# Loading and splitting a shared weight inside the first expert's steps instead of beside the first threshold search

**Trace summary.** One profiled execution on the slowest core, in us unless ns is written; L12 is line 12 of the kernel. 1 busy time (PEld: TensorE's weight loads), 2 busy tenths in 40 slices (PEclk: granted clock), 3 DMA queues, 4 the chain that ended last, 5 costly groups with the idle time before them and its releaser, 6 DMA issues.

```text
span 901.5 us, 18301 instructions
## 1 busy us (share of the span) xinstructions
PE 828.9 (92%) x6752; PEld 785.4 (87%) x6752; DVE 602.3 (67%) x1111; ACT 352.8 (39%) x765; POOL 270.1 (30%) x311
## 2 busy tenths in 40 slices
PE   5999999221999999999999999999999999999996
PEld 4999999111999999999999899999999998999995
DVE  7999996578667567756875577567567756873210
ACT  3777776112233423442343235223423442343332
POOL 3443343252014402430342034114402430342133
PEclk9999999555999999999999999999999999999999
DMA  7566661124002201220121012002201210121000
GB/s 279 192 227 210 224 222 57 65 88 143 25 1 84 101 9 47 73 73 0 47 96 49 0 70 96 26 0 87 98 7 47 73 73 0 47 96 50 1 1 27
DMA packets 22407, 70.03 MB, mean 78 GB/s; under 512 B 3040, under 2 KB 9312, under 8 KB 22368
## 3 DMA queue, kind: packets, MB, share of 16 engines
q1 hardware_dynamic: 19296, 60.06, 18.9%
q0 software_dynamic: 3072, 9.44, 3.2%
HBM read 60.05 MB, written 9.44 MB: 77 GB/s over the span
## 4 chain that ended last, share of the span: by engine, by line
PE 73%; DVE 5%; issue 2%; POOL 1%; ACT 1%; DMA 0%; POOLq 0%; DVEq 0%; ACTq 0%
PE ps L922 67%; PE ps L887 4%; DVE at_q L683 1%; PE ps L916 1%; PE ps L893 1%; DVE yT_lo L841 1%; PE ps L907 0%; ACT yT_hi L628 0%; DVE cuts L680 0%; DVE low L695 0%; DVE at_q L771 0%; DMA rows<-x_rows,gather_ids 0%; POOL act_lo L582 0%; POOL out L594 0%; PE ps L899 0%
## 5 line engine op out<-in xcount | busy, mean ns | idle before, releaser
L582 POOL TENSOR_TENSOR act_lo<-gate,act_hi 128x384 fp32r<-128x384 f32 x128 | 134.2, 1051 | 427.3 <-ACT act_hi L640 427.2
L635 ACT ACTIVATE gate<-ps,three 128x384 f32<-128x384 f32 x128 | 74.5, 582 | 239.3 <-PE ps L922 238.1
L922 PE MATMUL ps<-yT_hi,w_in_hi 128*128 128x384 f32 x384 | 132.0, 344 | 1.8 <-DVE yT_lo L841 1.8
L922 PE MATMUL ps<-w_out_hi,act_hi 128*128 128x384 f32 x384 | 131.1, 341 | 1.2 <-POOL act_lo L582 1.2
L922 PE MATMUL ps<-w_out_hi,act_lo 128*128 128x384 f32 x384 | 129.5, 337 | 0.0
L922 PE MATMUL ps<-yT_hi,w_in_lo 128*128 128x384 f32 x384 | 129.3, 337 | 0.0
L922 PE MATMUL ps<-yT_lo,w_in_hi 128*128 128x384 f32 x384 | 129.0, 336 | 0.0
L922 PE MATMUL ps<-w_out_lo,act_hi 128*128 128x384 f32 x384 | 128.7, 335 | 0.0
L846 DVE SCALAR_TENSOR_TENSOR gate<-gate,ps 128x384 f32<-128x384 f32 x128 | 70.7, 552 | 85.8 <-ACT gate L635 82.2
L623 ACT ACTIVATE act_hi<-ps 128x384 fp32r<-128x384 f32 x64 | 31.5, 492 | 156.9 <-PE ps L922 156.9
L829 DVE SCALAR_TENSOR_TENSOR act_lo<-ps,act_hi 128x384 fp32r<-128x384 f32 x64 | 35.6, 556 | 77.6 <-ACT act_hi L623 77.6
(11 more groups left out here) (160 smaller groups left out, 1636.5 us busy)
## 6 DMA issues: line engine op xcount, KB each, us to landing
raw<-in_w SPq DMA_DIRECT2D x48, 512.0 KB, 3.2
attn_wrk<-in_wrk SPq DMA_DIRECT2D x24, 770.5 KB, 4.6
attn_v<-in_v SPq DMA_DIRECT2D x24, 192.0 KB, 4.4
x_rows<-attn_x SPq DMA_DIRECT2D x24, 192.0 KB, 1.9
raw<-in_w_in SPq DMA_DIRECT2D x6, 512.0 KB, 5.8
raw<-in_w_out SPq DMA_DIRECT2D x6, 512.0 KB, 3.8
rows<-x_rows,gather_ids POOLq DMA_INDIRECT x24, 3.1
out<-rows,scatter_ids POOLq DMA_INDIRECT x24, 2.6
```

Of the source, the lines that this page charges most:

```text
L582: pool.tensor_tensor(act[1][:, (H1 + g) % 3, :], gate[:, g % 2, :], act[0][:, (H1 + g) % 3, :].bitcast(F32), ALU.subtract).then_inc(g_lo, 1)
L635: act_.activation(gate[:, g % 2, :], mid[g % 2], ACT.Relu, bias=three[:, 0:1]).then_inc(gate_relu, 1)
L922: last = pe.matmul(out_, w, d, start=start and n == 0, stop=stop and n == len(passes) - 1)
```

**Timings so far.**

- time, median of 3 runs: 907.64 us
- the profiled execution: time, span: 903.22 us, 901.5 us
- busy share of PE, DVE, ACT, POOL: 92%, 67%, 39%, 30%
- chain that ended last: PE, DVE: 73%, 5%
- first threshold search with its candidates, in the span: 170 to 199 us
- first matmul of the first expert: 224 us
- PE busy from 230 to 240, 240 to 250, 250 to 260 us: 10.00, 10.00, 9.78 us
- a load of a w_out piece (512 KB), issue to landing: 3.8 us (median)
- in the first expert, first matmul of the third product with w_out: 268.44 us
- ScalarE copy of one 128x1024 piece: 1.06 us

**Task.**

```python
def reference(**kw):
    # a recurrent attention over 4 x 8 heads, 768 steps, head size 48, gives x: [3072, 384]
    # moe: 8 experts, each takes CAP = 384 tokens, in the order of the sorted logits
    logits = x @ w_gate
    for idx in np.argsort(-logits.flatten()):
        tok, e = idx // E, idx % E
        if assigned[tok] < 0 and counts[e] < cap: assigned[tok] = e; counts[e] += 1
    for e in range(E):
        mask = assigned == e
        out[mask] = np.maximum(x[mask] @ w1[e], 0.0) @ w2[e]
    # moe2: one layer that all tokens share
    h = out @ w_in                            # [3072, 384] @ [384, 2048]
    g = h * np.clip(h + 3.0, 0.0, 6.0) / 6.0
    return g @ w_out                          # [2048, 384]
```

**Patch.** The loop that loaded and split w_out beside the search is gone. SyncE loads the six pieces behind the first expert's own six. ScalarE makes the high parts at steps i = 5, 6, 7 and g = 0, 1, 2 of the first expert; GpSimd makes the low parts of the first three ahead of its body and those of the other three in steps g = 0, 1, 2, each behind that step's own act_lo. TensorE waits for each piece at the product that first reads it. For this the bodies of expert 0 on GpSimd and ScalarE are written out ahead of the loop over experts.

```diff
--- before.py
+++ after.py
@@ -351,7 +351,8 @@
 LAG = 2
 LOADS = KC * F1 // PART
 FIRST = 2 * KC * F2 // PART
-SLOT_TURNS = (3 * FIRST // 4, FIRST // 4)
+SLOT_TURNS = (FIRST // 2, 0)
+OUT_AT_H, OUT_AT_G = (5, 6, 7), (0, 1, 2)
 
 LOCATE_AT, NAME_AT, GATHER_AT, CHOOSE_AT, XT_AT = 3, 8, 8, 11, 16
 SPLIT_AT = (8, 10, 12, 14)
@@ -505,7 +506,7 @@
         routed = sem("routed")
         above_ready, counted, full_ready, any_ready = sem("above_ready"), sem("counted"), sem("full_ready"), sem("any_ready")
         cand_ready, placed_ready, names_ready, named = sem("cand_ready"), sem("placed_ready"), sem("names_ready"), sem("named")
-        expert_lo = sem("expert_lo")
+        expert_lo, out_hi = sem("expert_lo"), sem("out_hi")
         expert_found, expert_seen, ids_ready = sem("expert_found"), sem("expert_seen"), sem("ids_ready")
         halves = [slice(i * TILES // 2, (i + 1) * TILES // 2) for i in range(2)]
         block = ctx.enter_context(nc.Block())
@@ -523,12 +524,6 @@
 
         @block.sync
         def _(sp):
-            for i in range(FIRST // 2):
-                load = FIRST // 2 + i
-                if i >= 2:
-                    sp.wait_ge(weights.split_lo, load - 1)
-                sp.dma_start(weights.raw[:, i % 2, :], io["w_out"][:, i * PART:i * PART + PART]).then_inc(weights.loaded[i % 2], 16)
-
             def load_expert(e):
 
                 sp.wait_ge(expert_found, e + 2)
@@ -536,13 +531,19 @@
                 which = sp.value_load(expert[0:1, 0:1], min_val=0, max_val=E - 1)
                 for i in range(2 * LOADS):
 
-                    if isinstance(e, int) and i < 2:
-                        sp.wait_ge(weights.split_lo, FIRST)
-                    else:
+                    if i < 2:
+                        sp.wait_ge(weights.split_lo, FIRST // 2 if isinstance(e, int) else FIRST)
+                    if not isinstance(e, int) or i >= 2:
                         sp.wait_ge(expert_lo, 2 * LOADS * e + 2 * LOADS + i - 1)
                     source = io["w1"] if i < LOADS else io["w2"]
                     sp.dma_start(weights.raw[:, i % 2, :], source[i % LOADS][which]).then_inc(weights.loaded[i % 2], 16)
             load_expert(-1)
+            for i in range(FIRST // 2):
+                if i < 2:
+                    sp.wait_ge(expert_lo, 2 * LOADS - 1 + i)
+                else:
+                    sp.wait_ge(weights.split_lo, FIRST // 2 + i - 1)
+                sp.dma_start(weights.raw[:, i % 2, :], io["w_out"][:, i * PART:i * PART + PART]).then_inc(weights.loaded[i % 2], 16)
             with sp.Fori(0, E - 1) as e:
                 load_expert(e)
 
@@ -550,9 +551,6 @@
         def _(pool):
             pool.wait_ge(ends_ready, 1)
             pool.partition_all_reduce(ends_all[:, :], ends[:, :], 128, bass.bass_isa.ReduceOp.max).then_inc(ends_shared, 1)
-            for i in range(FIRST // 2):
-                weights.lo(pool, flat_out, slice(i * PART, i * PART + PART), i % 2, FIRST // 2 + i)
-
             def take_ids(e):
 
                 pool.wait_ge(ids_ready, e + 2)
@@ -572,7 +570,15 @@
             for t in range(ET):
                 gather(t)
 
-            def body(e, more):
+            def split_out(i):
+                cols = slice(i * PART, i * PART + PART)
+                pool.wait_ge(out_hi, i + 1)
+                pool.tensor_tensor(flat_out[1][:, cols], weights.raw[:, i % 2, :], flat_out[0][:, cols].bitcast(F32),
+                                   ALU.subtract).then_inc(weights.split_lo, 1)
+            for i in range(len(OUT_AT_H)):
+                split_out(i)
+
+            def body(e, more, first=False):
                 pool.wait_ge(moved, 96 * e + 48)
                 pool.tensor_tensor(this_ids[:, :], new_ids[:, :], zeros[:, :], ALU.add)
                 for g in range(H2 + 1):
@@ -581,6 +587,8 @@
                         pool.wait_ge(act_hi, q + 1)
                         pool.tensor_tensor(act[1][:, (H1 + g) % 3, :], gate[:, g % 2, :],
                                            act[0][:, (H1 + g) % 3, :].bitcast(F32), ALU.subtract).then_inc(g_lo, 1)
+                    if first and g in OUT_AT_G:
+                        split_out(len(OUT_AT_H) + OUT_AT_G.index(g))
                     if more and g == GATHER_AT:
                         take_ids(e)
                     if more and GATHER_AT <= g < GATHER_AT + ET:
@@ -593,28 +601,35 @@
                 for t in range(ET):
                     pool.indirect_dma_start(out, bass.IndirectOffsetOnAxis(scatter_ids[:, t:t + 1], 0), rows[:, t, :], None
                                             ).then_inc(moved, 16)
-            run_experts(pool, body)
+            body(0, True, True)
+            with pool.Fori(1, E - 1) as e:
+                body(e, True)
+            body(E - 1, False)
             pool.wait_ge(moved, 96 * E)
 
         @block.scalar
         def _(act_):
             def split(e, i):
                 target, cols = split_target(i)
-                weights.hi(act_, target, cols, i % 2, LOADS * e + LOADS + SLOT_TURNS[i % 2] + i // 2)
+                early = isinstance(e, int) and e < 0
+                weights.hi(act_, target, cols, i % 2, LOADS * e + LOADS + SLOT_TURNS[i % 2] + i // 2
+                           + (0 if early else FIRST // 4))
+
+            def split_out(i):
+                act_.wait_ge(weights.loaded[i % 2], 16 * (SLOT_TURNS[i % 2] + LOADS + i // 2 + 1))
+                act_.activation(flat_out[0][:, i * PART:i * PART + PART], weights.raw[:, i % 2, :], ACT.Copy).then_inc(out_hi, 1)
 
             def take_x(e):
                 for k in range(KC):
                     act_.wait_ge(xT_ready, 3 * e + k + 4)
                     act_.activation(xT[0][:, k, :], feat[k], ACT.Copy).then_inc(xT_hi, 1)
 
-            for i in range(FIRST // 2):
-                weights.hi(act_, flat_out, slice(i * PART, i * PART + PART), i % 2, (FIRST // 2 if i % 2 == 0 else 0) + i // 2)
             for i in range(LOADS):
                 split(-1, i)
             take_x(-1)
             split(-1, LOADS)
 
-            def body(e, more):
+            def body(e, more, first=False):
                 for i in range(H1):
                     q = MIDS * e + i
                     act_.wait_ge(mid_ready, q + 1)
@@ -623,6 +638,8 @@
                     act_.activation(act[0][:, i % 3, :], mid[i % 2], ACT.Relu).then_inc(act_hi, 1)
                     if i in SPLIT_OWN_AT:
                         split(e - 1, EARLY + SPLIT_OWN_AT.index(i))
+                    if first and i in OUT_AT_H:
+                        split_out(OUT_AT_H.index(i))
                 for k in range(KC):
                     act_.wait_ge(y_ready, 3 * e + k + 1)
                     act_.activation(yT[0][:, k, :], feat[k], ACT.Copy).then_inc(yT_hi, 1)
@@ -640,12 +657,17 @@
                         act_.activation(act[0][:, (H1 + g - 1) % 3, :], gate[:, (g - 1) % 2, :], ACT.Copy).then_inc(act_hi, 1)
                     if more and g == XT_AT:
                         take_x(e)
+                    if first and g in OUT_AT_G:
+                        split_out(len(OUT_AT_H) + OUT_AT_G.index(g))
                     if more and g in SPLIT_AT:
                         split(e, SPLIT_AT.index(g))
                 for t in range(ET):
                     act_.wait_ge(res_ready, 3 * e + t + 1)
                     act_.activation(rows[:, t, :], last_ps[t], ACT.Copy, scale=1.0 / 6.0).then_inc(res_copied, 1)
-            run_experts(act_, body)
+            body(0, True, True)
+            with act_.Fori(1, E - 1) as e:
+                body(e, True)
+            body(E - 1, False)
 
         @block.vector
         def _(dve):
@@ -785,7 +807,7 @@
             def split(e, i):
 
                 target, cols = split_target(i)
-                dve.wait_ge(weights.split_hi, 2 * LOADS * e + FIRST + 2 * LOADS + i + 1)
+                dve.wait_ge(weights.split_hi, 2 * LOADS * e + FIRST // 2 + 2 * LOADS + i + 1)
                 dve.tensor_tensor(target[1][:, cols], weights.raw[:, i % 2, :], target[0][:, cols].bitcast(F32),
                                   ALU.subtract).then_inc(expert_lo, 1)
 
@@ -916,6 +938,9 @@
                         last = pe.transpose(feat[k][:, t * PT:(t + 1) * PT], rows[:, t, k * 128:(k + 1) * 128], ident[:, :])
                     last.then_inc(xT_ready, 1)
 
+            def rows_in(j):
+                return -(-(j + 1) * DM // PART)
+
             def product(out_, weight, data, start, stop):
                 passes = parts(weight, data)
                 for n, (w, d) in enumerate(passes):
@@ -928,8 +953,6 @@
             locate(-1)
             send_names(-1)
             transpose_x(-1)
-            pe.wait_ge(weights.split_lo, FIRST)
-
             def body(e, more):
                 for i in range(H1 + 1):
                     if i < H1:
@@ -950,7 +973,6 @@
                     if i > 0:
                         j = i - 1
                         pe.wait_ge(h_lo, H1 * e + j + 1)
```

(3 more changed lines are left out.)

**Forecast.** From the first search to the first expert, VectorE's chain of small operations bounds the kernel; afterwards TensorE, almost never idle. Gain 6.4 minus cost 3.2 gives 3.2 us less: 904.4 us, range 901.8 to 907.4.

**Effect.** Run time went down by 0.52%.

| | before | after |
|---|---|---|
| median of 8 runs each, on one chip | 907.49 us (904.42 to 909.86) | 902.62 us (901.15 to 904.63) |
| ratio | | 0.9948, 95% interval 0.9933 to 0.9963 |
| profiled execution: time, span | 903.22, 901.5 us | 903.22, 901.5 us |

The change makes the kernel 4.9 us (0.52%) faster. The two profiled executions have the same span; the one of before is faster than each of its eight timed runs, so the pair can't be subtracted as it stands.

The account below looks back on a forecast made before the run.

Parts of the forecast that it names:

- the two mechanisms behind it: Search: without GpSimd's splits VectorE gains 6.4 us. First expert: the six splits come back there and cost 3.2 us.
- The gain in the search: First threshold search: cuts, lows and comparisons return to undisturbed durations without GpSimd's splits, 2.0 + 2.3 + 2.1 = 6.4 us.
- The cost in the first expert: First expert: the six moved splits cost 0.4 + 2.1 + 0.7 = 3.2 us.
- The largest term: First expert, second half: ScalarE waits in order for the sixth piece, act_lo comes late, TensorE idles 2.1 us.
- the late candidates: First expert: the fifth split delays candidates TensorE waits for by about 2.1 us, mostly hidden behind ScalarE's wait.
- the 0.7 us for further collisions: First expert: allowance of 0.7 us for other collisions with the moved splits.
- The first half of the first expert: First expert, first half: three splits fall there; a delayed low makes yT_lo late, 0.4 us.
- The other side: First expert: sixth-load and candidate delays add up, search operations each wait out a split; cost 8 us, 909.2; no chance given.

**Why the prediction was right, and where its sizes were off.**

**The main cause.** GpSimd's subtractions of w_out stood beside the first threshold search and held up VectorE, whose chain TensorE waits for. Without them the five rounds take 21.2 us, where they took 27.6 and 29.9 us in two profiles of the kernel before. With these subtractions alone left out of the kernel before, and its loads and copies kept, the rounds also took 21.2 us and the kernel 7.8 us less (5.8 to 9.7). The Trainium skill ("SBUF — State Buffer", section "Who interferes with whom") says that a VectorE instruction with two SBUF inputs contends with a GpSimd instruction that reads SBUF and that the later one blocks until the other ends; the trace agrees: a small operation with both inputs in SBUF (fill, 128x8), which takes 0.17 us alone and began 0.24 us after a GpSimd subtraction, took 2.20 us and ended 0.03 us after it, and a gate operation with one input in PSUM kept its 0.56 us.

**The forecast of 904.4 us, from a gain of 6.4 and a cost of 3.2.** Measured were 902.62 us and a difference of 4.9. Both terms were too small: in the second profiles the gain was 10.7 us (8.7 in the search, 2.0 at its start) and the cost 5.9 (5.0 from the first yT_hi on, 0.9 before it). That the two errors, 4.3 and 2.7 us, had the same sign and mostly cancelled is luck; the direction and the two mechanisms behind it were right.

**The gain in the search, forecast as 6.4 us, was mis-sized.** It was read from one profiled execution in which one pair of comparisons was held up. In a second one two pairs were, and the rounds took 29.9 us: 8.7 us more than the changed kernel needs. A kernel with the same search and only the structure of the change had two as well, and 29.7 us. The read execution was the fastest known of the kernel before (903.2 us where all others on record had 904.4 to 910.5), and it lacked a stall of VectorE in each of the six looped experts that every other profile shows: the second one of the kernel before, both of the changed kernel, and those of the four kernels altered for this study. The step that failed is taking one execution's collisions for their usual size.

**An earlier start of the search was not forecast.** The all-reduce that the search waits for begins 8.1 to 8.4 us after the last operation of GpSimd in the attention in the four profiles without w_out's loads and copies there, and 9.7 to 10.6 us after it in the four with them, one of which had no subtractions. So 1.3 to 2.5 us are gained by moving the loads or the copies; it was 1.5 us between the first profiles of the two kernels, whose attention ended at nearly the same time (158.94 and 158.86 us). Which of the two, and by what way, was not tried.

**The cost in the first expert, forecast as 3.2 us, was 5.0 us from the first yT_hi on.** (yT_hi is the high part of the input of w_in; with it the second half of the expert begins.) The largest term held. The forecast put 2.1 us down to ScalarE waiting in order for the load of the sixth piece, which makes a low part late that the third product with w_out needs, and called the late candidates mostly hidden behind that. The load came when forecast (259.8 us, 7.6 us before the 267.4 of the old clock, as was all else there), the low part was ready at 262.8 us (forecast 270.5 on the old clock, which is 262.9 here), and TensorE started the third product 2.0 us late, 0.1 of it from before. The candidates, which GpSimd's fifth subtraction held for 2.3 us, came first: they stopped the matmuls for 1.5 us, and the low part stopped a weight load for another 0.4. The two delays overlapped, and either alone would have cost nearly as much: for the low part this is an estimate, from its end at 262.81 us, which does not hang on the candidates; the candidates alone, with ScalarE's wait moved out of the way, made that product 2.4 us late.

**The term that failed there is the 0.7 us for further collisions: it was 3.0 us.** From the third product to the eighth the delay grew from 2.0 to 5.0 us. The sixth subtraction held a small VectorE operation of the search for the next expert's tokens (fill) for 2.2 us, and GpSimd's next subtraction, an act_lo (the low part of the data that w_out is multiplied with), held the one after it for 0.9 (0.17 us each undisturbed). VectorE fell behind, which made a gate late (1.0 us of TensorE), and an act_lo after it (0.7 us); a late act_lo also held each of three weight loads for 0.3 to 0.4 us, the one of the third product among them. With the six subtractions cut down to 8 of 1024 columns the first expert took 54.12 us, as before the change, and the kernel 5.4 us less, although all loads, copies and waits stayed: the whole cost is GpSimd's subtractions, by what they hold up and by the loads that they make late.

**The first half of the first expert, forecast as 0.4 us,** for a VectorE operation of the search (low) that delays the low part of the input of w_in (yT_lo), lost 0.1 us by that: TensorE waits 0.34 us ahead of yT_lo instead of 0.22. From the end of the search to the first yT_hi the changed kernel takes 57.5 and 57.9 us and the kernel before 57.0 in both profiles, but with the subtractions cut down it also took 57.5. This is TensorE's clock at the start of the first expert (last section).

**The account closes.** Between the second profiles of both kernels, counted from the last attn_state update (the end of the attention) on: 2.05 (start of the search) + 8.69 (rounds) - 0.90 (to the first yT_hi) - 5.02 (first expert) + 0.65 (the other seven) = 5.5 us. The attention itself ended 1.3 us later in that execution of the changed kernel (158.60 against 157.33 us), which leaves 4.2, beside 4.1 us between the two spans, and 4.9 and 3.8 us between the medians of the two comparisons. In the first profiles, which have the same span, the search and its start won 8.0 us, the first expert lost 5.4, and the other seven lost 2.6, by the stall that only this execution of the kernel before was without. The attention ended between 155.5 and 158.9 us in the four profiles with the loads beside the search and between 158.6 and 159.0 in the four without; whether the change has a part in this stays open.

**The other side, 909.2 us,** asked that the delays of the sixth load and of the candidates add up and that the search operations of the first expert each wait out a split, 8 us in all. The two delays overlapped instead, and only some of the operations waited so long; the cost was between the two forecasts, and the gain was also larger.

**The structure** (two bodies written out, six waits of TensorE per expert) was left out of the forecast, rightly: added to the kernel before it gave a ratio of 1.0004 (0.9989 to 1.0019).

**What to carry to other kernels.**

A GpSimd operation on SBUF costs most beside a chain of small VectorE operations that everything waits for; moved beside busy matmuls it still costs where that chain's results are due: here the same six subtractions cost 6.4 to 8.7 us at the old place and 5.0 us at the new one. Look, at the new place, for the VectorE operations on SBUF whose results TensorE waits for in order, before counting loads and copies. And where gain comes from collisions, take two profiles of the kernel before: how many operations are hit varies by execution, here by 2.3 us.

**What the runs showed of the hardware that was not expected.**

- In seven of the eight profiles (two of each kernel and four of altered ones) VectorE stands still for about 1.5 us ahead of the first `full` (the comparison that reads the first counts of a search) of each looped expert, with the note "remote", and TensorE loses about 0.4 us by it; in one profile of the kernel before it is absent and a looped expert takes 84.4 instead of 84.8 to 85.0 us. VectorE's instructions are the same in number and order in the kernels before and after. What it waits for stays open.
- TensorE's granted clock at the first expert rose at different times after its first matmul. The start was at 225.24 us in the second profile of before and at 215.71 us in that of after; the columns are busy times with counts, then PEclk, DMA share and GB/s:

```profile
226.00:227.00 1.00, 1.00 (x4) 1.00 (x4) 0.61 (x2) 0.73 (x1) 0.00 (x0) 0.50 0.00 0
227.00:228.00 1.00, 1.00 (x7) 1.00 (x7) 0.99 (x1) 0.06 (x1) 0.00 (x0) 0.96 0.00 0
```

```profile
218.00:219.00 1.00, 1.00 (x4) 1.00 (x4) 0.47 (x1) 0.01 (x1) 0.00 (x0) 0.50 0.00 0
219.00:220.00 1.00, 1.00 (x5) 1.00 (x5) 0.49 (x1) 0.48 (x1) 0.00 (x0) 0.67 0.53 98
```

  At 0.50 (1.2 GHz) one of these matmuls starts every 0.32 us, at 1.00 (2.4 GHz) every 0.17 us. By the shares of 0.50 and 1.00 in these slices the rise came 1.8 us after the first matmul in the one and about 3.9 us after it in the other; 2.1 us more at half pace are about 1 us, and from the first matmul to the first yT_hi the two took 30.40 and 31.36 us. Over all eight profiles the rise came 1.8 to 2.5 us after the first matmul in the three with GpSimd's subtractions beside the search and 2.8 to 4.0 us after it in the five without them. TensorE was busy without a break, at 0.50, since the transposes of the tokens 2.2 us before that matmul, and had run only short bursts at 0.50 in the search. Why the delay differs, and whether the shorter search is the reason, stays open.
